# Attention, dense layer and routed experts on one core: three early token lists in one load, two row buffers, and a reordering on GpSimd

**Trace summary.** One profiled execution on the slowest core, in us unless ns is written; L12 is line 12 of the kernel. 1 busy time (PEld: TensorE's weight loads), 2 busy tenths in 40 slices (PEclk: granted clock), 3 DMA queues, 4 the chain that ended last, 5 costly groups with the idle time before them and its releaser, 6 DMA issues.

```text
span 1261.6 us, 20457 instructions
## 1 busy us (share of the span) xinstructions
PE 1212.1 (96%) x6734; PEld 959.8 (76%) x6735; DVE 758.0 (60%) x1041; ACT 631.2 (50%) x1088; POOL 522.5 (41%) x379
## 2 busy tenths in 40 slices
PE   5799999999999999999999998999999999999996
PEld 4577777877777777777777876788888888888884
DVE  4698788788887887888889678100232323292400
ACT  3556666566665665666654543333333343333332
POOL 3244234243244432433434143344555455554543
PEclk8899999999999999999999999899999999999998
DMA  8300301104003020020001215311233333352311
GB/s 271 77 20 1 68 3 43 27 1 67 3 1 71 1 62 9 1 68 1 34 1 67 70 53 174 98 42 42 92 123 111 106 108 101 108 186 94 96 37 37
DMA packets 75039, 81.24 MB, mean 64 GB/s; under 512 B 52191, under 2 KB 52191, under 8 KB 73954
## 3 DMA queue, kind: packets, MB, share of 16 engines
q1 hardware_dynamic: 55890, 60.32, 17.0%
q0 software_dynamic: 7568, 20.03, 4.7%
q10 hardware_dynamic: 11520, 0.09, 0.5%
HBM read 61.70 MB, written 20.02 MB: 65 GB/s over the span
## 4 chain that ended last, share of the span: by engine, by line
PE 76%; DVE 8%; POOL 5%; issue 4%; ACT 3%; DMA 2%; SPq 0%; DVEq 0%; ACTq 0%; POOLq 0%
PE ps L1078 69%; PE ps L1354 2%; POOL g_lo L544 2%; POOL xx L484 1%; POOL xx L479 1%; PE ps L1170 1%; DVE u L938 1%; DVE u L931 1%; PE ps L1151 1%; DVE W L923 1%; DMA Araw<-in_moe_w_out 1%; DVE u L935 1%; DVE u L940 1%; PE ps L1095 1%; PE ps L1122 1%
## 5 line engine op out<-in xcount | busy, mean ns | idle before, releaser
L1078 PE MATMUL ps<-W,A 128*128 (+1 forms) x1872 | 451.0, 396 | 2.1 <-ACT A L682 1.3
L1078 PEld LDWEIGHTS ps<-W,A 128*128 128x128 f32 x1872 | 348.2, 189 | 73.7 <-issue 3.2
L544 POOL TENSOR_TENSOR g_lo<-u,g_hi 128x512 fp32r<-128x512 f32 (+1 forms) x144 | 186.6, 1296 | 438.8 <-ACT g_hi L638 417.5
L1078 PE MATMUL ps<-wout,g_hi 128*128 128x512 f32 x1088 | 339.1, 393 | 0.2 <-POOL g_lo L544 0.2
L1078 PEld LDWEIGHTS ps<-wout,g_hi 128*128 128x128 f32 x1088 | 204.2, 188 | 43.5 <-POOL g_lo L544 0.7
L1078 PE MATMUL ps<-A,G 128*128 128x512 f32 x768 | 210.4, 409 | 6.4 <-DVE u L940 3.8
L1078 PE MATMUL ps<-wout,g_lo 128*128 128x512 f32 x544 | 212.3, 390 | 0.0
L938 DVE COPY_PREDICATED u<-big,th 128x512 f32<-128x512 uint8 (+1 forms) x144 | 182.3, 1266 | 23.4 <-DVE u L935 23.2
L923 DVE CAST W<-xn 128x1024 fp32r<-128x1024 f32 x28 | 21.5, 767 | 282.4 <-PE ps L1078 281.8
L1078 PEld LDWEIGHTS ps<-A,G 128*128 128x128 f32 x768 | 135.6, 189 | 69.9 <-issue 39.8
L630 ACT ACTIVATE u<-ps 128x512 f32<-128x512 f32 (+1 forms) x144 | 82.6, 574 | 124.7 <-PE ps L1078 101.6
(11 more groups left out here) (178 smaller groups left out, 1220.0 us busy)
## 6 DMA issues: line engine op xcount, KB each, us to landing
xn<-in_moe_w SPq DMA_DIRECT2D x32, 512.0 KB, 3.7
xn<-in_x SPq DMA_DIRECT2D x32, 256.0 KB, 7.4
x_rows<-xx SPq DMA_DIRECT2D x8, 1024.0 KB, 5.3
spare<-in_moe_w SPq DMA_DIRECT2D x16, 512.0 KB, 4.3
sp<-in_moe_w SPq DMA_DIRECT2D x16, 512.0 KB, 4.7
win<-in_moe_w_in SPq DMA_DIRECT2D x4, 1024.0 KB, 12.2
Araw<-in_moe_w_out SPq DMA_DIRECT2D x6, 512.0 KB, 8.3
spare<-in_moe_w_out SPq DMA_DIRECT2D x2, 512.0 KB, 6.5
```

Source lines behind the costliest of these rows:

```text
L544: nc.gpsimd.tensor_tensor(g_lo[:, c % GR, 0:n], u[:, c % 2, 0:n], g_hi[:, c % GR, 0:n], ALU.subtract).then_inc(g_lo_made, 1)
L1078: return nc.tensor.matmul(o, l, r, start=start, stop=stop)
```

**Starting point.**

- time, median of three runs: 1266.42 us
- all three: 1264.46, 1266.42, 1266.78 us
- profiled execution: time: 1263.37 us
- profiled execution: span: 1261.6 us
- TensorE busy: 1212.1 us, 96% of the span
- VectorE busy: 758.0 us, 60%
- ScalarE busy: 631.2 us, 50%
- GpSimd busy: 522.5 us, 41%
- mean granted TensorE clock: 0.986 of full speed

**Task.**

```python
# attention: x (8, 8, 512, 64), state (8, 8, 32, 64)
a  = softmax(scale * x @ state.T);  xread = a @ state      # 512 rows a batch
a2 = softmax(scale * state @ x.T);  sread = a2 @ x         #  32 rows a batch
x = concat([xread, sread]) -> (8 * 544, 512)               # 4352 token rows
# dense layer
h = x @ w_in;  x2 = (h - tanh(h)) @ w_out                  # 512 -> 2048 -> 512
# routed experts, top 1 of 8
logits = x2 @ w_gate
expert_idx = argmax(logits, axis=1)
gate_w = softmax(logits)[row, expert_idx]
out[mask_e] = gate_w * (relu(x2[mask_e] @ w1[e]) @ w2[e])  # 512 -> 1024 -> 512
```

**Patch.** Four things change, all around the first tiles of the expert phase.

1. The lists of tiles 0, 1 and 2 come in one DMA into a new buffer `early_take` (128 x 3 entries) at step f = 2 of tile 8, where before only list 0 was loaded. The separate loads of list 1 (f = 12) and list 2 (after `xe_copies(1)`) are gone.
2. `xg` becomes two buffers. Rows of tiles 0 and 2 go to xg[0], those of tile 1 and of all from tile 3 on to xg[1]. GpSimd issues gathers 0 and 1 together at step f = 10 of tile 8, and gather 2 where gather 1 was, when the rows of tile 0 have been turned.
3. On GpSimd `enter(B, ...)`, the last rows' entries, stands ahead of `he_lo_of(0)`. Behind it, ScalarE's load of list 3 takes its place in the table from `early_start` (one column longer) and so waits for table_written alone; the wait for starts_ready is moved behind `he_copies(1)`.
4. SyncE waits, before it loads the first w2 chunk of the second expert in order (c = 12), until gather 3 has landed.

```diff
-        xg = Araw[:, 3072:3584]
+        xg = [Araw[:, 3072:3584], Araw[:, 3584:4096]]
...
+        early_take = sb("early_take", [P, FIRST, 2], I32)
...
                 sp.wait_ge(chunks_split, c - RING + 1)
+                if c == ECHUNKS + RING:
+
+                    sp.wait_ge(gathered, 16)
                 i = c % ECHUNKS
...
             def gather(j):
-                pool.wait_ge(take_loaded, 16 * (j + 1))
+                pool.wait_ge(take_loaded, 16 * (j - FIRST + 1))
                 pool.sem_inc(gathers_begun, 1)
-                nc.gpsimd.indirect_dma_start(xg, None, x2_dram, bass.IndirectOffsetOnAxis(ap=take[:, 0:1], axis=0)
+                nc.gpsimd.indirect_dma_start(xg[1], None, x2_dram, bass.IndirectOffsetOnAxis(ap=take[:, 0:1], axis=0)
                                              ).then_inc(gathered, 16)
+
+            def gather_early(j):
+                pool.wait_ge(early_take_loaded, 16)
+                pool.sem_inc(gathers_begun, 1)
+                nc.gpsimd.indirect_dma_start(xg[j % 2], None, x2_dram,
+                                             bass.IndirectOffsetOnAxis(ap=early_take[:, j, 0:1], axis=0)
+                                             ).then_inc(early_gathered[j], 16)
...
-                    gather(0)
+                    gather_early(0)
+                    gather_early(1)
...
             xe_lo_of(0)
-            regather(1)
-
+            pool.wait_ge(xe_turned, 1)
+            gather_early(2)
             xe_lo_of(1)
-            regather(2)
+            enter(B, range(SR // P))
             he_lo_of(0)
-            enter(B, range(SR // P))
             pool.wait_ge(x2_stored, 16 * (B + B))
...
-                        load_take(0, first=True, starts=early_start)
+                        r = act.value_load(early_start[0:1, 0:1], min_val=0, max_val=TABLE - FIRST * P)
+                        act.dma_start(early_take[:], table[ds(r, FIRST * P), :].rearrange("(j p) v -> p j v", p=P)
+                                      ).then_inc(early_take_loaded, 16)
...
-                    if f == 12:
-                        load_take(1, starts=early_start)
...
             xe_copies(1)
-            load_take(2, starts=early_start)
             gate_exp(B, SR // P)
             he_copies(0, first=True)
             relu(1)
             xe_copies(2)
-            act.wait_ge(starts_ready, 1)
             act.wait_ge(table_written, 16 * (1 + NT))
-            load_take(3)
+            load_take(FIRST, first=True, starts=early_start)
             y_scale(0, first=True)
             he_copies(1)
+            act.wait_ge(starts_ready, 1)
...
-            def turn_rows(j, bank):
-                pe.wait_ge(gathered, 16 * (j + 1))
+            def turn_rows(j, of, bank, early=False):
+                if early:
+                    pe.wait_ge(early_gathered[j], 16)
+                else:
+                    pe.wait_ge(gathered, 16 * (j - FIRST + 1))
```

More of the change, by code:

```diff
@@ L70, in attention_moe_kernel @@
     EARLY = B - 1
-    assert EARLY * S >= E * FIRST * P
+    assert EARLY * S > E * FIRST * P
     RL = 15
@@ L185, in attention_moe_kernel @@
         first_e = sb("first_e", [P, 2], F32)
-        early_f = sb("early_f", [P, FIRST], F32)
-        early_start = sb("early_start", [P, FIRST], I32)
+        early_f = sb("early_f", [P, FIRST + 1], F32)
+        early_start = sb("early_start", [P, FIRST + 1], I32)
+        early_take = sb("early_take", [P, FIRST, 2], I32)
         count = sb("count", [P, E], F32)
@@ L276, in attention_moe_kernel @@
         tables_ready = sem("tables_ready")
+        early_take_loaded = sem("early_take_loaded")
+        early_gathered = [sem(f"early_gathered{j}") for j in range(FIRST)]
         take_loaded = sem("take_loaded")
@@ L568, in _ @@
             scatter(last)
-            pool.wait_ge(gathered, (last + (1 + AHEAD)) * 16)
+            pool.wait_ge(gathered, (last + (1 + AHEAD - FIRST)) * 16)
             pool.wait_ge(scattered, (last + 1) * 16)
@@ L695, in load_take @@
                 if not first:
-                    act.wait_ge(gathered, 16 * j)
+                    act.wait_ge(gathered, 16 * (j - FIRST))
                 act.dma_start(take[:], table_rows(j, starts)).then_inc(take_loaded, 16)
@@ L968, in choose_order @@
                 link(nc.vector.tensor_scalar(fe, fe, float(TOK), None, ALU.mult))
-                link(nc.vector.scalar_tensor_tensor(early_f[:], iota_j[:, 0:FIRST], float(P), fe.to_broadcast([P, FIRST]),
+                link(nc.vector.scalar_tensor_tensor(early_f[:], iota_j[:, 0:FIRST + 1], float(P), fe.to_broadcast([P, FIRST + 1]),
                                                     ALU.mult, ALU.add))
@@ L1165, in turn_logits @@
                 last.then_inc(LT_turned, 1)
-            def turn_rows(j, bank):
-                pe.wait_ge(gathered, 16 * (j + 1))
+            def turn_rows(j, of, bank, early=False):
[3 more added lines that the diff above has]
+                    pe.wait_ge(gathered, 16 * (j - FIRST + 1))
                 for k in range(K):
-                    last = nc.tensor.transpose(bank[:, P * k:P * (k + 1)], xg[:, P * k:P * (k + 1)], ident[:])
+                    last = nc.tensor.transpose(bank[:, P * k:P * (k + 1)], of[:, P * k:P * (k + 1)], ident[:])
                 last.then_inc(xe_turned, 1)
@@ L1270, in side_work @@
                 if t == B and f == 13:
-                    turn_rows(0, P0)
+                    turn_rows(0, xg[0], P0, early=True)
                 if t + 1 < B:
@@ L1376, in _ @@
             turn_logits(B, LT_last, SR // P)
-            turn_rows(1, PXT)
+            turn_rows(1, xg[1], PXT, early=True)
             turn_h(0)
@@ L1384, in _ @@
             gemm1_lo(1, 0)
-            turn_rows(2, PXT)
+            turn_rows(2, xg[0], PXT, early=True)
             gemm2(0, 0)
@@ L1391, in expert_tile @@
                 gemm1(j, expert_of(j))
-                turn_rows(j + 1, PXT)
+                turn_rows(j + 1, xg[1], PXT)
                 pe.wait_ge(y_scaled, j - 1)
```

**Estimate beforehand.** TensorE's two waits for gathered rows and the slower clock behind them bound the kernel: 3.00 + 4.67 + 4.89 = 12.56 us goes, 0.5 comes back, so 12.06 off the median 1266.42 gives 1254.4 us; range 1250.8 to 1259.6.

**Effect.** The edit saved 0.87% of the run time.

The changed kernel takes 1254.71 us (median of five runs, 1251.77 to 1258.15) against 1266.42 (five runs, 1264.46 to 1267.21): ratio 0.9913, 95% interval 0.9887 to 0.9938. Run again later beside other runs of the kernel before it gave 0.9915 (0.9899 to 0.9931). Predicted were 1254.4 us and a gain of 12.06; the medians differ by 11.71.

What follows compares the result with a forecast made beforehand.

Steps and rivals of the forecast that it cites:

- What bounds the kernel: TensorE waits 3.00 us before turn_rows(2) and 4.67 before turn_rows(3), and works slower behind each; 12.56 us lost.
- The clock behind each gap: TensorE's granted clock falls while it stands, so the same work behind the two gaps takes 4.89 us longer.
- rival A: The wait moves to turn_rows(4): 3.1 us plus 1.85 of clock; gain 7.6, time 1258.8; chance 0.10.
- The additive picture: In the sum, 3.00, 4.67 and 4.89 us for the two gaps are added to 12.56.
- Gather 2 and the one list load: Gather 2 goes out near 752.6 and the first gap of 3.00 us goes; the one list load costs 0.
- Entries ahead of he_lo_of(0), cost 0: On GpSimd, entries end by 768.4 and he_lo_of(0) by 770.8, before 772.8; 2.0 us to spare.
- tables_ready ... stays there: VectorE's tables_ready stays at 773.25, the lo part now lying over the instructions just before L1050.
- turn_rows(3) is reached one clean step after: TensorE reaches turn_rows(3) at 781.00, one clean step after 768.75; no wait, 0.3 us to spare.
- List 3 and gather 3: List 3 goes out near 771.8, gather 3 near 777, landing at 780.7, before turn_rows(3) at 781.00.
- The hold, contention at tile 4, 0.5 us: SyncE's chunks, held to about 781, slow list 4 and gather 4; turn_rows(4) waits 0.5 us.
- B: Rival: the wait at turn_rows(3) stays in part, 3.3 us plus 2.45 of clock; gain 6.8, time 1259.6; chance 0.09.
- D: Rival: GpSimd stands at early_take_loaded in the dense phase, making the kernel slower; 1269; chance 0.02.

Runs made afterwards that it cites:

- e12: Kernel before with 40 identity transposes put before turn_rows(3), filling the second gap, and tile 2's round written out; ratio to before 0.9984.
- e1: Kernel before with only the one list load, two row buffers and early gathers; old GpSimd order, list 3 behind starts_ready, no hold; ratio to before 0.9905.
- e9: As e1 but with a single row buffer, so only the one list load is left of the change; ratio to before 0.9899.
- e5: Changed kernel with he_lo_of(0) ahead of the entries again; last g_lo to turn_rows(5) 55.46 us (changed kernel 56.77), no ratio.
- e6: Changed kernel with SyncE held until gather 4 instead of gather 3 has landed; last g_lo to turn_rows(5) 57.62 us (changed kernel 56.77), no ratio.
- e7: Changed kernel with tile 2's first half on TensorE and tile 1's GpSimd round ahead of the tables_ready wait; last g_lo to turn_rows(5) 54.90 us.
- e11: The changed kernel run again, unaltered; ratio to the kernel before 0.9915, last g_lo to turn_rows(5) 56.47 us.
- e8: The edits of e1 and e7 together on the kernel before: no hold, old GpSimd order, list 3 behind starts_ready; ratio to before 0.9936.
- e4: Changed kernel without SyncE's wait for gather 3 (the hold); ratio to the kernel before 0.9917.
- e3: Kernel before with only SyncE's wait for gather 3 ahead of the second expert's first w2 chunk; ratio to before 0.9971.
- e2: Kernel before with only the entries ahead of he_lo_of(0) and list 3 taken from early_start behind table_written alone; ratio to before 0.9956.

**Why the prediction was right, and where its steps were not.**

**What bounds the kernel: right.** Two waits and a clock behind each. The stretch lost 10.83 and 11.13 us in two profiles of the forecast 12.06, and the steps are within 0.8 of clean ones. How the gain divides among the parts was wrong in two places: the list load reaches much further than I said, and the new order is not free (both below).

**The clock behind each gap: right for the second** (e12: 3.07 us in all, which is 15.32 - 12.25; the prediction laid 2.45 of it to the matmuls and 0.5 to the transposes). The 2.45, and the 1.85 of rival A, set lengths of two views against each other: 7.91 and 7.31 count from a group's first matmul, 5.46 only from the end of the instructions before, which overlap with it. Counted as the first two, a clean group takes 5.7, so the matmuls lost 2.2 and 1.6. The sum is untouched, since its 4.89 comes from the steps. The additive picture, each gap with its own price, was bookkeeping and not mechanism: the second gap ends when gather 3 lands, so what the first gap's slow clock costs TensorE shortens the second wait (argued from the chain; no run removed the first gap alone).

**Gather 2 and the one list load: right in place, far too small in reach.** I gave it the first gap alone and called the list load itself worth 0, because the two DMA issues it saves are hidden. What it saves is not those issues but GpSimd's wait for list 2, behind which he_lo_of(0), the entries, list 3 and gather 3 were queued. e1 and e9 show that it cures both gaps: 11.4 of the 12.1 us. The profile before had said so: list 2, issued at 761.74, took 5.6 us to land among chunk loads, GpSimd stood idle ahead of gather 2,

```profile
768.19 1.19 POOL L491 DMA_INDIRECT Araw<-x_rows,take  x1 [4.41 <-issue]
```

and the entries were issued 6 us after their data was ready. I used the row for the entries and did not ask what followed if only the wait went.

**Entries ahead of he_lo_of(0), cost 0: wrong.** The step that failed is "tables_ready ... stays there", with "turn_rows(3) is reached one clean step after". Measured against the g_lo, tables_ready had 22.8 us before, 23.2 in the changed kernel and 22.5 in the old order (e5). I had placed the collision of GpSimd's lo part with VectorE's table work rightly (predicted the instructions just before L1050; it was L1061, the next but one before it, at 2.95) but held it for neutral, and had not asked who besides gather 3 stands behind tables_ready. TensorE does: its matmul comes 2.2 us after it (777.31 to 779.52). That is the 0.68 us of the first step, and the step follows tables_ready from run to run: 12.26 in e5, 12.93 in the changed kernel, 13.41 in e6, with tables_ready at 22.5, 23.2 and 23.8, and 12.27 in e7, where the wait is passed later. The Trainium skill, "SBUF — State Buffer", section "Who interferes with whom", says the two instructions lock each other out; the 2.95 agrees, and so do the 1.95 and 1.96 us that another VectorE instruction with two inputs took in e1 and e5, where the lo part lay earlier (the same instruction takes 0.17 in the changed kernel).

**List 3 and gather 3: right in size.** List 3 left 21.82 us behind the g_lo, in my forecast 21.3 (771.8 - 750.46); gather 3 at 26.73 against 26.5, and it landed in time.

**The hold, contention at tile 4, 0.5 us: right in kind, short in length.** List 4 plus gather 4 took 11.1 us with the registers between, exactly the 11.1 that I took from before, but split 3.11 and 7.16 instead of 4.65 and 5.63. The steps show 0.45 before tile 4 as said (0.19 in e11), and another 0.78 before tile 5 (0.73) that I had not: 0.47 of it is a stop between turn_rows(4) and gemm2. e6 has 0.47 too, behind its own late gather, and e8 has 0.44 where turn_rows had not waited. What TensorE does in this time the profile does not say. In e4 that stop is absent and steps (3) to (5) take 25.17 us together, against 25.73 and 25.42 in the changed kernel, so the hold gains nothing and may cost up to half a microsecond.

**Rivals.** A was seen in e3 and not in the changed kernel. B's wait at turn_rows(3) came in no profile of the changed kernel, but in e8, with 1.45 us. D (GpSimd held in the dense phase) did not come: the list load was long there, the second gather took 0.98 us, and tile 8 took as long as before.

What stays open: why the chunk loads slow gather 3 in e8 (5.86 us, issued 0.6 behind the first chunk load) and not in e4 (at most 4.4, issued 1.3 behind it); and the 1 us or so behind turn_rows(5) by which the profiles differ.

**What to carry to other kernels.**

An edit that hides nothing by its own duration can still be the one that counts, if what it removes is a wait with other engines' work queued behind it: follow the queue to its end before calling it zero. When two parts of a change are each enough for the same gap, their gains do not add, and only runs with one part alone show which is needed. A gap on TensorE costs its length and then the slower clock, here 3.07 us for a wait of 4.67.

**What the runs showed of the hardware.**

- TensorE that stood for 4.67 us took 3.07 us longer for its next step; with the time filled by transposes it took 0 longer (e12). After 3.00 us (before, without the second wait), 3.22 (e2) and 3.25 (e3) it was 1.8, 1.6 and 1.7, but 2.7 after 3.07 (e12, without the 4.37 of the transposes) and 2.58 after 2.67 (e3, a further stop of 0.65 included), so the price does not follow the length alone. After stops of 0.39 to 0.47 us the groups of 24 matmuls took 5.7 us as ever, and so they did after 1.45 in e8 and 1.40 in e6.
- The end of the dense phase moved by up to 5.3 us between profiles. It came by 751.7 us where the granted clock from 45 to 60 us was 1.00 and from 752.8 on where it was 0.76 to 0.89. Its spread is larger than most effects of this study and makes a stretch measured behind it the better gauge.
- List loads of 1 KB took 1.7 us when alone and up to 6.5 among 512 KB weight loads (e3); gathers of 256 KB 3.1 (before) and up to 7.2 (changed kernel).
- While GpSimd's lo parts ran, a VectorE instruction with two inputs that takes 0.47 us otherwise took 2.95 (changed kernel), 3.44 (e6) and 4.18 (e7), and one of 0.17 took 1.95 (e1).
